# Fewer filler products in the prologue: nine and one instead of thirteen and two

**Profiler page.** The page is one execution under the profiler, slowest core; times in us unless marked ns, Lnnn a source line. Parts: engine busy times, 40 slices in busy tenths (PEclk is TensorE's granted clock), DMA queues, the critical chain, the costliest instruction groups (busy, mean ns, idle before and its releaser), DMA issues.

```text
span 636.8 us, 9809 instructions
## 1 busy us (share of the span) xinstructions
PE 624.7 (98%) x3488; PEld 556.4 (87%) x3489; DVE 292.2 (46%) x767; ACT 245.1 (38%) x518; POOL 75.1 (12%) x120
## 2 busy tenths in 40 slices
PE   8999999999999999999999999999999999999995
PEld 8888999898989898989898998989887788888884
DVE  5576556524512124512124424445467744771681
ACT  5775546422402012401013311312335754773671
POOL 6560000000000000000000001000011222221221
PEclk9999999999999999999999999999999999999998
DMA  8644134007999993300002321042356968593541
GB/s 271 206 123 141 46 104 145 23 1 226 237 262 223 273 246 140 101 31 0 0 0 75 111 96 60 14 122 92 115 154 214 374 201 265 186 367 82 162 158 22
DMA packets 51314, 90.27 MB, mean 142 GB/s; under 512 B 13128, under 2 KB 17736, under 8 KB 51280
## 3 DMA queue, kind: packets, MB, share of 16 engines
q1 hardware_dynamic: 47088, 82.15, 43.0%
q0 software_dynamic: 3520, 7.53, 4.7%
q10 hardware_dynamic: 672, 0.15, 0.1%
HBM read 64.15 MB, written 27.08 MB: 143 GB/s over the span
## 4 chain that ended last, share of the span: by engine, by line
PE 94%; DVE 2%; DMA 1%; issue 1%; ACT 1%; POOL 0%; ACTq 0%; POOLq 0%; DVEq 0%
PE ps_h L1101 31%; PE ps_y L1101 30%; PE ps_y L1187 10%; PE ps_h L1187 9%; PE ps_s L1013 3%; PE ps_o L1058 2%; PE ps_h L1001 2%; PE ps_s L1202 2%; PE ps_t L1028 1%; PE ps_s L1078 1%; PE ps_h L1125 1%; DMA raw<-u 1%; PE ps_t L1176 1%; PE ps_t L1068 1%; DVE w_lo_a L759 1%
## 5 line engine op out<-in xcount | busy, mean ns | idle before, releaser
L667 ACT ACTIVATE ht_hi<-ps_h 128x384 fp32r<-128x384 f32 (+1 forms) x104 | 48.5, 467 | 236.9 <-PE ps_h L1101 230.0
L1101 PE MATMUL ps_h<-xt_hi,w_hi_a 128*128 128x384 f32 (+1 forms) x400 | 131.0, 327 | 0.0
L1101 PE MATMUL ps_h<-xt_hi,w_lo_a 128*128 128x384 f32 (+1 forms) x400 | 129.4, 324 | 0.0
L1101 PE MATMUL ps_h<-xt_lo,w_hi_a 128*128 128x384 f32 (+1 forms) x400 | 129.4, 323 | 0.0
L1101 PE MATMUL ps_y<-w_hi_a,ht_hi 128*128 128x512 f32 x288 | 115.6, 401 | 0.0
L1101 PE MATMUL ps_y<-w_hi_a,ht_lo 128*128 128x512 f32 x288 | 112.7, 391 | 0.0
L1101 PE MATMUL ps_y<-w_lo_a,ht_hi 128*128 128x512 f32 x288 | 112.4, 390 | 0.0
L888 DVE SCALAR_TENSOR_TENSOR ht_lo<-ps_h,ht_hi 128x384 fp32r<-128x384 f32 (+1 forms) x104 | 54.7, 526 | 119.9 <-ACT ht_hi L667 119.6
L1101 PEld LDWEIGHTS ps_h<-xt_hi,w_hi_a 128*128 128x128 f32 x400 | 75.4, 188 | 0.5 <-DVE ht_lo L888 0.2
L1101 PEld LDWEIGHTS ps_h<-xt_lo,w_hi_a 128*128 128x128 f32 x400 | 75.4, 188 | 0.4
L1101 PEld LDWEIGHTS ps_h<-xt_hi,w_lo_a 128*128 128x128 f32 x400 | 75.3, 188 | 0.0
(11 more groups left out here) (162 smaller groups left out, 839.8 us busy)
## 6 DMA issues: line engine op xcount, KB each, us to landing
raw<-u SPq DMA_DIRECT2D x40, 512.0 KB, 4.7
x_sorted<-xg SPq DMA_DIRECT2D x4, 4112.0 KB, 43.7
raw<-w SPq DMA_DIRECT2D x32, 512.0 KB, 4.1
x<-u SPq DMA_DIRECT2D x24, 512.0 KB, 5.9
vt<-v SPq DMA_DIRECT2D x17, 256.0 KB, 2.9
xg<-x_sorted POOLq DMA_DIRECT2D x13, 257.0 KB, 5.2
kt<-k SPq DMA_DIRECT2D x8, 384.0 KB, 4.9
x_sorted<-xg SPq DMA_DIRECT2D x1, 2313.0 KB, 44.0
```

Of the source, the lines that this page charges most:

```text
L667: a.activation(ht_hi[:, pos, 0:P * tiles], ps_h[:, pos % 2, 0:P * tiles], ACT.Relu).then_inc(h_hi_done, 1)
L1101: ins = mm(dst, hi_lo[l], rhs_hi_lo[r], start=(first and n == 0), stop=(last and n == 2))
```

**Old kernel.**

| what | before |
|---|---|
| median of three runs | 637.68 us (637.34 to 638.15) |
| profiled execution: time, span | 638.43 us, 636.8 us |
| TensorE busy | 624.7 us, 98% |
| VectorE, ScalarE, GpSimd busy | 46%, 38%, 12% |
| share of the chain that ended last | TensorE 94%, fillers (line 1001) 2% of the span |
| median from issue to landing of the query loads before 45 us | 4.1 us |
| mean granted clock | 0.996 of full speed |

**Computes.**

```python
x = attention(q, k, v)            # 2 x 8 heads x 576 x 64, causal window of 64
# first mixture: every token through all 4 experts
for e in range(4):
    h = np.maximum(x @ w1[e], 0.0)              # (1152, 512) @ (512, 1024)
    out += p[:, e:e + 1] * (h @ w2[e])          # (1152, 1024) @ (1024, 512)
# second mixture: tokens with x @ w_skip > 0 go to one of 8 experts by argmax
h = np.maximum(xc[mask] @ u1[e], 0.0)
y[mask] = gate_w[mask, None] * (h @ u2[e])
out[do_compute] = xc + y
```

**Patch.** The head of the prologue issues 9 filler products instead of 13, and each of the eleven steps, as well as the place behind the last one, 1 instead of 2. That is 21 products instead of 37 in the prologue. The fillers later in the kernel keep their counts.

```diff
     PROLOGUE = steps_for(FIRST_CHUNKS[0][1])
-    FILL_FIRST, FILL = 13, 2
+    FILL_FIRST, FILL = 9, 1
     PROLOGUE_PIECES = [1, 2, 4, 5]
```

**Estimate beforehand.** The prediction took TensorE's first 23.7 us, up to the first expert's first product, as the bound; 1.6 + 0.4 + 0.4 = 2.4 us at best, less about 0.4 us for late loads, left 2.0 us: 635.7 us, range 634.9 to 637.3.

**Effect.** Change in run time: -0.16%.

| | before | changed | ratio, 95% interval |
|---|---|---|---|
| 22 runs of each | 638.03 us (637.14 to 639.35) | 637.15 us (636.30 to 637.92) | 0.9984 (0.9978 to 0.9990) |
| profiled execution: time, span | 638.43, 636.8 us | 637.65, 636.0 us | |

The change made the kernel faster by 0.16%, which is 1.02 us by the ratio (0.64 to 1.40). That is half of the forecast 2.0 us, and under the bound of 0.2% for most of its interval. (The forecast was worked out from a first median of 637.68 us; the 22 runs of the kernel before gave 638.03 us.)

What follows compares the result with a forecast made beforehand.

Steps and rivals of the forecast that it cites:

- the likeliest class: Whole kernel: faster by over 0.2%, given 0.66, against 0.23 for within 0.2% and 0.11 for slower.
- What the prologue gives lasts: After the prologue: everything follows the first expert's first product, at 23.70 us, so the prologue's gain should last to the end.
- Four head products give 1.6 us: Head: four products of 0.45 us go, 1.8 us; keys there at about 5.6 us at worst; 1.5 to 1.8 us gained.
- The middle steps give 0.4 us: Middle steps of the prologue: they can quicken by some 0.4 us in all, with ScalarE the second limit.
- ScalarE as the second limit: Middle steps of the prologue: ScalarE is busy 3.84 of 4 us, which limits what fewer fillers can give.
- The last three steps give 0.4 us, the first ones nothing: Last three steps: about 0.4 us leave the chain before xt_hi; first steps: fillers filled idle time, waiting for VectorE's prob.
- 0.4 us taken back by late loads: Prologue: a late key tile or first weight tile, DMA engines full from 8 to 16 us, takes back about 0.4 us.
- Twelve products, 5.3 us of TensorE: Prologue steps: twelve products fewer, 5.3 us of TensorE at 0.45 us a product, most of it slack.
- the granted clock was full in the whole prologue: Prologue of the kernel before: TensorE's granted clock read as full throughout, falling to half only at the end.
- Rival, the fillers hold the clock: Prologue: clock falls to 1.2 GHz, about 3.5 us lost against 2 won, 639.2 us; held unlikely, slower given 0.11.

**Why the prediction was right or wrong.**

The measured cause: what is clear of the noise comes from the one filler less in each step. With the steps alone changed (thirteen filler products at TensorE's start, the head, and one in each step) the kernel took 637.13 us, a ratio to before of 0.9980 (0.9970 to 0.9990); with the head alone changed (nine and two) 637.78 us, a ratio of 0.9998 (0.9987 to 1.0009); with both 637.15 us, 0.9984 (0.9978 to 0.9990). In the traces the steps bring the first dense product 0.7 us forward. The shorter head brings it 0.1 to 0.4 us forward alone and 0.3 to 0.6 us together with the steps, depending on when the loads land; in the times that share is not clear of the noise. The forecast was 635.7 us with a range to 637.3 us: the direction was right and the measured time lies inside the range near its end, but the gain forecast, 2.0 us, was twice the measured 1.02 us, and the likeliest class, faster by over 0.2%, was missed by the ratio of 0.16%.

- **What the prologue gives lasts: held for the first mixture.** The first dense product started 1.30 us earlier (22.40 in place of 23.70 us), in a second trace 1.31 us, and the lead was still 1.33 us at 475 us. Behind that the single traces scatter: at the first transpose of gathered tokens (490.64 us in the kernel before) the two traces of the changed kernel led by 0.90 and 1.75 us, as the kernel before had lost 0.69 us in a wait.
- **Four head products give 1.6 us: mis-sized, the largest error.** They gave 0.63 us. The eight passes were 1.7 us long, but the scores then waited 1.29 us for the second query load, issued at 1.48 us, which landed at 6.14 us and not near 5.6 us. The forecast took the median of 4.1 us over many query loads. This very load took 3.6 us in the kernel before (it landed at 5.12 us) and 3.6 to 4.7 us over eight traces, and the forecast had no term for that spread. (Scores at 5.6 us would also have been 1.3 us ahead of 6.91 us, and not 1.5.) And a lead in front of the steps need not last through them: with the head alone changed, scores that led by 1.16 us left a first dense product that led by 0.39 us, as ScalarE waited 1.19 us for the first weight tile ahead of the exponentials of step 4; in a second trace 1.47 us became 0.12 us.
- **The middle steps give 0.4 us: mis-sized.** 0.14 us from step 4 to step 7. The reason given, ScalarE as the second limit, held: with its weight pieces moved out of these steps, the stretch went from 4.92 to 4.56 us.
- **The last three steps give 0.4 us, the first ones nothing: held, a little small.** 0.59 us behind the scores of step 7, -0.06 us before those of step 4.
- **0.4 us taken back by late loads: not seen in the changed kernel's two traces, and likely real in others.** There the first weight tile landed at 11.04 and 10.76 us, ahead of its use at 11.79 us. In three other traces it landed at 12.06 to 12.78 us, one of them with the changed kernel's own fillers. Put into the changed kernel, where this use and the first dense product lie 10.61 us apart, such a landing would leave a lead of 0.3 to 1.0 us in place of 1.30 us; that is an estimate from these rows.
- **"Twelve products, 5.3 us of TensorE" and "the granted clock was full in the whole prologue": wrong readings.** A pass took 0.21 us in the head of the kernel before (26 passes from 1.31 to 6.91 us) and 0.11 us in the steps (four in 0.45 us). The head ran at half clock, 1.2 GHz, and the steps at 2.4 GHz. The windows print 1.00 for the time ahead of the trace's first clock record, which says full only from 6.79 us. The twelve products were therefore 0.22 us each, 2.7 us in all. The Trainium skill, "TensorE: Matmul & The Clock Gate", section "What's actually happening", says that "the default state is throttled, and activity releases the throttle"; by that rule, the trace agrees: 0.21 us a pass first, 0.11 us later.
- **Rival, the fillers hold the clock: not seen in the changed kernel's two traces, and real one step further.** The clock rose at 4.3 and 5.9 us there, ahead of the scores at 6.28 and 6.25 us, and stayed full through the steps. With the same nine products at the head, two other traces had it rise only at 7.0 and 7.3 us, behind the start of the scores at 5.83 and 5.44 us, which then took 1.19 in place of 0.68 us. Without any filler it rose only at 13.75 us, the first dense product came at 23.39 us, and the kernel took 637.90 us (635.51 to 640.65), as before. So the fillers that are left are worth about 0.9 us (637.90 less 636.98 us, the changed kernel in the same comparison), and the first dense product, 0.99 us later, agrees.

The gain of 1.02 us (0.64 to 1.40) and the lead of 1.30 us are not the same thing. In a second set of runs (12 of the changed kernel, 35 of the kernel before) the means differ by 1.14 us, of which 0.80 us were gained in the traced span, and 0.34 us outside it, where no trace shows the cause. In the span the mean gain is thus below the 1.30 us of the traces. Two things can take from it, and how often each comes is open: the late weight tile above, and a stretch at half clock as in one trace, where from 475.3 to 478.7 us six filler passes took 1.63 us in place of 0.92 us.

**What to carry to other kernels.**

Work that only fills time is worth removing as far as the next wait, so ask of each removed piece which load or engine ends the wait behind it. At the start of a kernel take the landing of a load from several traces and not from one: here the same load took 3.6 to 4.7 us. When two cuts stand ahead of the same limit, time each alone, and before comparing two traces see whether their loads landed alike. Compare the spans beside the times, since a part of a gain can lie outside the trace. Check a clock column against the length of equal instructions, since a column can show full clock for a stretch for which there is no record.

**What the runs showed of the hardware that had not been expected.**

The moment at which TensorE's clock rose varied from one execution to the next: with 26 passes from 1.31 us on, at 6.79 and 6.26 us; with 18 passes, at 4.3, 5.9, 4.7, 7.3 and 7.0 us. In the last two the first scores, at 5.44 and 5.83 us, still ran at half clock.

The clock fell to half once at 475.3 us, where TensorE was 75% busy in the microsecond before and 94% or more from then on, among products of eight and nine columns and with one wait of 0.25 us; the kernel before had the same wait and kept its clock. It fell once more inside a wait of 3.08 us. Both times it stayed at half for 3.4 us. The Trainium skill, same page, section "What's actually happening", has the fall follow idle time. The second case agrees; in the first, no idle stretch of that kind is in the trace.

The loads' landings moved too, in opposite ways. In four traces the second query load landed at 5.12 to 5.69 us and the second key tile, issued at 4.88 us, at 10.83 to 11.54 us; in the other four the queries landed at 5.91 to 6.18 us and the keys at 9.24 to 9.81 us. These loads were issued at the same times, and kernels with the same work up to there gave both.
